# Earlier first list and row tiles, a later third routing phase, and nine readerless products in a fused attention and two-layer MoE kernel

## The edit

- Before the first pivots, VectorE's constants (memsets, the prefix columns) move behind the first test's compares. `marks` computes what `close` needs from the found threshold ahead of the loop of `search`; `close` keeps the rest, and now has the running count of the list in it.
- In phase 0 the list's bases are computed within `close_list(0)`, ahead of phase 1's pivots; ScalarE makes the sides first, and VectorE `list_rows(0)` before phase 1's compares. The row tiles of slot 0 come one place earlier on every engine. Phase 1's pivots go to another bank.
- The first expert's w1 is loaded in two halves of its columns, its w2 only after the gather has landed; the stores that fill the padding of the second buffer move from the start to behind w1 and w2 of slot 1.
- `bounds(1)`, `search(1)` and `close(1)` move from ahead of slot 0 to behind its first hidden tile, and the rest of slot 0's routing (pivots, list, compares, counts of phase 2, row tiles of slot 1) moves later in the slot.
- Nine products of 512 columns, whose result nothing reads, stand between TensorE's row tiles and tests ahead of slot 0.

```diff
@@ -526,6 +526,16 @@
+def load_w1_halves(eng, sh, w1):
+    full = 2 * P
+    for h in range(2):
+        cols, landed = slice(h * F // 2, (h + 1) * F // 2), (sh.w1_first, sh.w1_in)[h]
+        eng.dma_start(sh.w1[:, 0:2, cols], w1[0:full, cols].rearrange("(j p) n -> p j n", p=P)).then_inc(landed, 16)
+        for half in (slice(0, P // 2), slice(P // 2, P)):
+            eng.dma_start(sh.w1[half, 2, cols], w1[full:DM, cols]).then_inc(landed, 16)
 W1LOAD, W2LOAD = 16 * 3, 16
...
@@ -534,7 +544,9 @@
-    if p == 0:
+    if s == 0 and p == 0:
+        act.wait_ge(sh.w1_first, W1LOAD)
+    elif p == (0 if s else FT // 2):
         act.wait_ge(sh.w1_in, s * W1LOAD + W1LOAD)
...
@@ -761,6 +773,10 @@
+        def pivot_bank(k, t):
+            return p_s if (k, t) == (1, 0) else p_a
         def work(n):
...
@@ -773,18 +789,31 @@
         def _(sp):
-            for e in range(NE):
-                rows = sh.xs2[e * REGION:e * REGION + CAP, :].rearrange("(j p) n -> p j n", p=P)
-                sp.dma_start(rows, pad[:, :, :].to_broadcast([P, CT, YW])).then_inc(padded, 16)
+            def pad_regions(regions):
+                for e in regions:
+                    rows = sh.xs2[e * REGION:e * REGION + CAP, :].rearrange("(j p) n -> p j n", p=P)
+                    sp.dma_start(rows, pad[:, :, :].to_broadcast([P, CT, YW])).then_inc(padded, 16)
             for k in range(NE):
...
                     sp.wait_ge(sh.w1_low, FT * k)
-                load_w1(sp, sh, a["moe_w1"][bass.ds(e, 1), :, :].rearrange("e k n -> (e k) n"))
+                w1 = a["moe_w1"][bass.ds(e, 1), :, :].rearrange("e k n -> (e k) n")
+                if k:
+                    load_w1(sp, sh, w1)
+                else:
+                    load_w1_halves(sp, sh, w1)
+                if k == 1:
+                    pad_regions(range(0, NE // 2))
                 if k:
                     sp.wait_ge(sh.w2_low, FT * k)
+                else:
+                    for x in raw_in[0]:
+                        sp.wait_ge(x, 16)
                 load_w2(sp, sh, a["moe_w2"][bass.ds(e, 1), :, :].rearrange("e k n -> (e k) n"))
+                if k == 1:
+                    pad_regions(range(NE // 2, NE))
             for s in range(2):
...
@@ -942,11 +971,14 @@
             pivot_row(0, 1)
+            sides(0)
             pivot_row(1)
-            sides(0)
-            high_w1(0, range(FT))
-            for j in range(CT):
-                row_tile(0, j)
+            high_w1(0, range(0, FT // 2))
+            row_tile(0, 0)
+            high_w1(0, range(FT // 2, 6))
+            row_tile(0, 1)
+            high_w1(0, range(6, FT))
+            row_tile(0, 2)
             begin(act, hh2_done, rh_done)
...
@@ -955,9 +987,9 @@
                         result(e - 1, f)
-                    if f == 4 and kn:
+                    if f == (4 if e else 5) and kn:
                         pivot_row(kn)
-                    if f == (4 if e + 2 < NE else 1) and e + 1 < NE:
+                    if f == ((4 if e else 5) if e + 2 < NE else 1) and e + 1 < NE:
                         sides(e + 1)
...
@@ -1034,21 +1066,12 @@
-            V.memset(un, 0.0)
-            V.memset(star_sum, 0.0)
-            V.memset(upper[:, :], BIG)
-            V.memset(ones_row[:, :], 1.0)
-            V.memset(half_t[:, :], 0.5)
-            V.memset(ones_p, 1.0)
-            V.memset(tiny[:, :], 1e-9)
-            V.tensor_copy(pivot[:, :], M[:, 0, 0:1])
-            for g in range(2):
-                V.tensor_scalar(prefix[:, g, NT:], slot_col[:, 0:1].to_broadcast([P, 2]), 0.5, None, ALU.mult)
             V.tensor_reduce(best[:, :], M[:, :, :], AX.X, ALU.max)
...
             V.tensor_copy(v[:, :], best[:, :])
+            V.memset(upper[:, :], BIG)
...
@@ -1123,10 +1146,18 @@
+            def marks():
+                V.tensor_scalar(same, eid[:, :], star[:, :], None, ALU.is_equal)
+                V.tensor_scalar(closing, order[:, :], star[:, :], NEG, ALU.is_equal, ALU.mult)
+                V.tensor_scalar(next_upper[:, :], lower[:, :], 1.0 + 2.0 ** -22, 1e-30, ALU.mult, ALU.add)
+                V.tensor_scalar(upper_b, lower[:, :], 1.0 - 2.0 ** -22, 1e-30, ALU.mult, ALU.add)
             def search(k):
...
                 a8 = above8[:, :, :].rearrange("p i c -> p (i c)").rearrange("p (c i) -> p c i", c=C8)
+                marks()
                 dve.reg_load(go, missed[0:1, 0:1].bitcast(I32))
...
@@ -1220,35 +1251,32 @@
                     V.scalar_tensor_tensor(v[:, :], tie[:, :], -BIG, v[:, :], ALU.mult, ALU.add)
+                    marks()
                     d()
...
             def close(k):
-                V.tensor_scalar(same, eid[:, :], star[:, :], None, ALU.is_equal)
-                V.tensor_scalar(closing, order[:, :], star[:, :], NEG, ALU.is_equal, ALU.mult)
+                d()
+                V.scalar_tensor_tensor(listed[:, :], v[:, :], lower[:, :], same, ALU.is_ge, ALU.mult)
                 V.tensor_scalar(order_i[0:1, k:k + 1], star[0:1, :], -1.0, float(NE), ALU.mult, ALU.add).then_inc(order_ready, 1)
                 V.tensor_tensor(star_sum, star_sum, star[:, :], ALU.add)
-                V.tensor_scalar(upper[:, :], lower[:, :], 1.0 + 2.0 ** -22, 1e-30, ALU.mult, ALU.add)
-                V.tensor_scalar(upper_b, lower[:, :], 1.0 - 2.0 ** -22, 1e-30, ALU.mult, ALU.add)
-                d()
-                V.scalar_tensor_tensor(listed[:, :], v[:, :], lower[:, :], same, ALU.is_ge, ALU.mult)
+                V.tensor_tensor(upper[:, :], next_upper[:, :], upper_b, ALU.max)
+                d()
+                V.tensor_tensor_scan(run[:, k % 2, :], ones_p, listed[:, :], 0.0, ALU.mult, ALU.add)
                 if k < NE - 2:
                     V.tensor_tensor(M[:, :, :], M[:, :, :], per_tile(closing), ALU.add)
-                    V.tensor_tensor(upper[:, :], upper[:, :], upper_b, ALU.max)
-                d()
+                d()
+                V.tensor_copy(n_run[:, k % 2:k % 2 + 1], run[:, k % 2, NT - 1:NT]).then_inc(run_ready, 1)
...
-                g = k % 2
                 V.scalar_tensor_tensor(un, listed[:, :], NEG, un, ALU.mult, ALU.add)
...
                     V.tensor_reduce(best[:, :], M[:, :, :], AX.X, ALU.max)
-                V.tensor_tensor_scan(run[:, g, :], ones_p, listed[:, :], 0.0, ALU.mult, ALU.add)
-                d()
-                if k < NE - 2:
+                    d()
                     V.tensor_tensor(v[:, :], best[:, :], un, ALU.add)
-                V.tensor_copy(n_run[:, g:g + 1], run[:, g, NT - 1:NT]).then_inc(run_ready, 1)
-                if k < NE - 2:
+                    if k == 0:
+                        list_bases(0)
                     d()
...
@@ -1346,8 +1375,16 @@
                 compare(0, i, 0)
+            V.memset(un, 0.0)
+            V.memset(star_sum, 0.0)
+            V.memset(ones_p, 1.0)
             reached(0, 0)
             first_bound(0)
+            V.memset(ones_row[:, :], 1.0)
+            V.memset(half_t[:, :], 0.5)
+            V.memset(tiny[:, :], 1e-9)
+            for g in range(2):
+                V.tensor_scalar(prefix[:, g, NT:], slot_col[:, 0:1].to_broadcast([P, 2]), 0.5, None, ALU.mult)
             for i in range(AC):
...
@@ -1357,21 +1394,16 @@
             choices()
-            list_bases(0)
-            compare(1, 0)
-            compare(1, 1)
             list_rows(0)
-            for i in range(2, AC):
+            for i in range(AC):
                 compare(1, i)
             reached(1)
+            row_tile(0, 0)
             first_bound(1)
-            row_tile(0, 0)
+            row_tile(0, 1)
             compare_few(1)
-            row_tile(0, 1)
+            row_tile(0, 2)
             reached_few(1)
-            row_tile(0, 2)
-            bounds(1)
-            search(1)
...
@@ -1431,43 +1463,56 @@
                 kc, kn = closes(e), opens(e)
-                if kc:
+                if kc and e:
                     close(kc)
-                elif e + 1 < NE:
+                elif e + 1 < NE and not kc:
                     list_bases(e + 1)
                 low_hidden(e, 0)
+                if e == 0:
+                    bounds(1)
+                    search(1)
+                    close(1)
+                    low_hidden(e, 1)
                 if kc:
...
                     remaining(NE - 1)
-                low_hidden(e, 1)
+                if e:
+                    low_hidden(e, 1)
                 low_hidden(e, 2)
...
                     route(e - 1, slice(0, CT), p_s[:, 0:CT * NE])
-                if kc:
+                if kc and e:
                     list_bases(kc)
-                elif e + 1 < NE:
+                elif e + 1 < NE and not kc:
                     list_rows(e + 1)
-                if kn:
+                if kn and e:
                     compare(kn, 0)
                 low_hidden(e, 4)
-                if kn:
+                if kn and e:
                     compare(kn, 1)
                 low_hidden(e, 5)
```

(58 more changed lines are left out.)

## The program it belongs to

```python
def _moe_ref(x, w_gate, w1, w2):                       # N, D, E, F = 3072, 320, 8, 1024
    logits = x @ w_gate
    order = np.argsort(-logits.flatten())
    assigned, counts = -np.ones(N), np.zeros(E)
    for idx in order:                                  # best (token, expert) pairs first
        tok, e = idx // E, idx % E
        if assigned[tok] >= 0 or counts[e] >= N // E:  # an expert is full at 384 tokens
            continue
        assigned[tok] = e; counts[e] += 1
    for e in range(E):
        out[assigned == e] = np.maximum(x[assigned == e] @ w1[e], 0.0) @ w2[e]

def reference(...):
    attn_out = _attn_ref(...)                          # gated recurrent attention, 4 x 8 heads, 768 x 40
    x = attn_out.transpose(0, 2, 1, 3).reshape(3072, 320)
    x = _moe_ref(x, ...)
    return _moe2_ref(x, ...)                           # argmax expert of 8 per token, scaled by its softmax
```

## Baseline

| what | us |
|---|---|
| time, median of 3 runs | 750.67 (748.88 to 751.15) |
| time of the profiled execution | 752.21 |
| span of the profile | 750.5 |
| TensorE matmul busy | 682.6 (91%) |
| VectorE busy | 487.9 (65%) |
| GpSimd busy | 404.7 (54%) |
| ScalarE busy | 292.2 (39%) |
| TensorE busy in 195 to 240 (nine stretches of 5 us) | 24.7 of 45, granted clock 0.50 |

### One profiled run, no edit

The page is one execution under the profiler, slowest core; times in us unless marked ns, Lnnn a source line. Parts: engine busy times, 40 slices in busy tenths (PEclk is TensorE's granted clock), DMA queues, the critical chain, the costliest instruction groups (busy, mean ns, idle before and its releaser), DMA issues.

```text
span 750.5 us, 16499 instructions
## 1 busy us (share of the span) xinstructions
PE 682.6 (91%) x5111; PEld 646.5 (86%) x5111; DVE 487.9 (65%) x1460; ACT 292.2 (39%) x762; POOL 404.7 (54%) x550
## 2 busy tenths in 40 slices
PE   0899999999647999999999999997999999999994
PEld 0799999999426898998999999897999999999994
DVE  5899999999565666768674554464363674647641
ACT  4423223222003553544545454533242652625620
POOL 8778878787106746664767667425050334334321
PEclk9999999999655999999999999997799999999998
DMA  8976766762464424335343454548353157163310
GB/s 276 251 188 187 193 181 186 195 184 64 146 186 136 139 86 129 117 117 168 112 129 106 126 186 143 164 139 258 125 158 96 64 155 231 53 190 98 122 37 20
DMA packets 99642, 109.58 MB, mean 146 GB/s; under 512 B 39053, under 2 KB 83726, under 8 KB 99568
## 3 DMA queue, kind: packets, MB, share of 16 engines
q1 hardware_dynamic: 88384, 84.27, 39.5%
q0 software_dynamic: 4080, 12.61, 5.2%
q10 hardware_dynamic: 7104, 11.80, 4.7%
HBM read 89.45 MB, written 20.02 MB: 146 GB/s over the span
## 4 chain that ended last, share of the span: by engine, by line
PE 53%; DVE 6%; issue 3%; DMA 3%; DVEq 3%; ACT 2%; SPq 1%; POOL 1%; POOLq 0%
PE bank L597 6%; PE bank L598 6%; PE bank L599 6%; PE bank L607 4%; PE bank L609 4%; PE bank L608 4%; PE bank L1720 3%; PE bank L601 3%; PE bank L600 3%; PE bank L1722 3%; PE bank L1721 3%; PE bank L576 3%; DMA parts_raw<-rows 2%; PE bank L1568 2%; DVEq L1293 1%
## 5 line engine op out<-in xcount | busy, mean ns | idle before, releaser
L560 POOL TENSOR_TENSOR parts_w2l<-all_w,parts_w2h 128x320 fp32r<-128x320 f32 x128 | 111.0, 890 | 124.2 <-ACT parts_w2h L547 123.9
L620 DVE SCALAR_TENSOR_TENSOR l_hl<-bank,l_hh 128x384 fp32r<-128x384 f32 (+1 forms) x168 | 82.6, 493 | 109.4 <-ACT l_hh L616 108.6
L616 ACT ACTIVATE l_hh<-bank 128x384 fp32r<-128x384 f32 (+1 forms) x168 | 73.7, 439 | 174.2 <-PE bank L601 174.0
L597 PE MATMUL bank<-l_xh,parts_w1h 128*128 128x384 f32 x256 | 92.1, 360 | 2.8 <-DVE l_xh L590 1.7
L598 PE MATMUL bank<-l_xl,parts_w1h 128*128 128x384 f32 x256 | 86.9, 339 | 0.0
L599 PE MATMUL bank<-l_xh,parts_w1l 128*128 128x384 f32 x256 | 86.8, 339 | 0.0
L607 PE MATMUL bank<-parts_w2h,l_hh 128*128 128x320 f32 x208 | 67.9, 326 | 0.0
L608 PE MATMUL bank<-parts_w2l,l_hh 128*128 128x320 f32 x208 | 65.2, 313 | 0.0
L609 PE MATMUL bank<-parts_w2h,l_hl 128*128 128x320 f32 x208 | 65.2, 313 | 0.0
L1720 PE MATMUL bank<-parts_w2h,l_hh 128*128 128x320 f32 x192 | 65.1, 339 | 0.0
L554 POOL TENSOR_TENSOR parts_w1l<-all_w,parts_w1h 128x384 fp32r<-128x384 f32 x64 | 62.1, 1005 | 0.2
(11 more groups left out here) (257 smaller groups left out, 1799.2 us busy)
## 6 DMA issues: line engine op xcount, KB each, us to landing
all_w<-in_moe_w SPq DMA_DIRECT2D x16, 1024.0 KB, 5.8
all_w<-in_moe_w SPq DMA_DIRECT2D x10, 1280.0 KB, 6.3
all_w<-in_moe_w SPq DMA_DIRECT2D x32, 256.0 KB, 6.4
all_w<-in_moe_w ACTq DMA_DIRECT2D x6, 1280.0 KB, 8.4
att_kT<-in_kT SPq DMA_DIRECT2D x24, 256.0 KB, 2.7
att_qD<-in_qT SPq DMA_DIRECT2D x48, 128.0 KB, 3.1
att_qT<-in_qT SPq DMA_DIRECT2D x24, 256.0 KB, 3.0
rows<-tok_pad SPq DMA_DIRECT2D x8, 483.0 KB, 8.0
```

The costliest lines, as they stand in the source:

```text
L560: ops.tensor_tensor(sh.w2l[:, r, p, :], sh.w2[:, p, :], sh.w2h[:, r, p, :].bitcast(FP), ALU.subtract).then_inc(sh.w2_low, 1)
L597: T.matmul(dst, sh.w1h[:, r, k, f], xh[:, k, :], start=k == 0, stop=False)
L616: return nc.scalar.activation(hh, src, ACT.Relu)
L620: return nc.vector.scalar_tensor_tensor(hl, src, 0.0, hh.bitcast(FP), ALU.max, ALU.subtract)
```

## On the chip

The edit cost 0.97% of the run time.

The changed kernel takes 757.75 us (median of 6 runs, 754.19 to 764.65) against 751.06 us (6 runs, 748.88 to 759.47) before: ratio 1.0097, 95% interval 1.0057 to 1.0136, slower by 1%. The runs of both kernels fall into two groups some 8 us apart (one run of six of the kernel before, two of the changed one are in the upper group), and the profiled execution of the changed kernel, 764.65 us with a span of 762.8, is of the upper one.

The account below looks back on a forecast made before the run. TensorE was taken as nearly always busy from 250 us on, so the change is worth what the first slot ends earlier: 2.1 + 2.7 - 0.4 - 1.6 = 2.8 us, giving 747.9 us, in 744.8 to 751.0.

Parts of the forecast that it names:

- The front: Ahead of slot 0: phase 1's test ends about 2.1 us earlier, the way to the first up product stays about the same.
- The clock: Slot 0's first up products: TensorE, kept busy, has the full clock when they begin, 2.7 us won.
- More idle in the up products: Slot 0's second hidden tile, now holding phase 1's bounds, search and closing: about 0.4 us more idle than 1.15.
- GpSimd's last low parts and the last row tile: Slot 0's down products: list no earlier, so w2's last two low parts and last row tile late, about 1.6 us.
- The strongest way to the other side: Late second gather beside padding stores holds slot 1's row tiles some 5 us, clock falls: 753 us; chance of slower 0.12.

## Review

### Why the prediction was wrong

Times marked "after the copy" are counted from VectorE's last copy of the logits, which ends attention. Slot 0 and slot 1 are the first two experts. The forecast was 2.8 us less: 2.1 from an earlier start of slot 0, 2.7 from the clock, less 0.4 for more idle time in the up products and 1.6 for late low parts and a late last row tile. Measured were 6.7 us more.

- **The front: right.** I expected the first expert 2.1 us earlier (constants and closing off VectorE's way, the list ahead of the compares). It begins 2.7 us earlier: 36.1 against 38.8 us after the copy. The test that should end 2.1 us earlier ends 1.9 earlier, and the way from there to the first up product, forecast as unchanged, is 0.8 shorter.
- **The clock: right, the gain a little too large.** I expected TensorE to be at full clock (2.4 GHz, granted 1.00) when the up products begin, worth 2.7 us. The products run at 0.17 us from the second one on, where they ran at 0.32 for 5.4 us before; the first 16 take 3.2 us instead of 5.3, so 2.1 us are won. Without the nine readerless products (in a variant where GpSimd doesn't stall) the granted clock of the 10 us around the start is 0.56 instead of 0.96 and slot 1 starts 2.1 us later.
- **More idle in the up products, 0.4 us: right.** TensorE waits 0.61, 0.43 and 0.49 us for hidden tiles, together 0.4 more than the 1.15 before. The stage shrinks by 1.3 us, 0.4 less than the clock's 2.1 and this idle time give; the code products that moved into it and the restarts behind three waits instead of one are there, not priced one by one.
- **GpSimd's last low parts and the last row tile, 1.6 us: the step that failed, by its size.** I expected GpSimd's last two low parts of w2 and the last row tile to come late by 1.6 us in all. The mechanism was named, but it cost 7.7 us: 4.74 us of standing, about 1.7 us of half clock behind it (nine down products in 2.7 instead of 1.5 us, and 24 counting products in 2.03 instead of 1.51), and 1.28 us for the last row tile. The down products as a whole take 8.2 us longer. I had not laid the times side by side. The list is complete at 53.5 us after the copy (53.2 before), and TensorE reaches the first product that needs the seventh low part at 53.5 too. Behind the list come 3.7 us of issuing three gathers on GpSimd and 0.9 us for the part. In the kernel before the same 4 us of issuing were hidden: TensorE's down products began 4 us later relative to the list, and 24 counting products of 1.45 us, which the change moved further back, stood ahead of the seventh step. And a stall of that length brought TensorE down to 1.2 GHz (granted clock 0.66 over the next 5 us), which no term of the sum had.
- **The main cause of the measured outcome** is this order in slot 0: the routing pieces of slot 1's list are late while everything else is early, and GpSimd, which works in program order, holds two low parts of w2 behind the gather that waits for the list. With the third routing phase and the routing pieces of slot 0 alone put back where they stood, the list is complete at 48.8 us after the copy instead of 53.5, the wait for the low part is gone, and the kernel took 750.31 us against 752.68 before. The same pair with the padding stores at the start: 748.57 us against 751.55 before with the pieces put back, 757.52 against 752.68 with the late pieces kept; slot 0 took 29.3 us in the one trace and 37.8 in the other. Which of the pieces matters (bounds, search and closing behind the first hidden tile, or the list's products behind the last up tile) was not separated.
- **The strongest way to the other side, as I had put it** (the gather, beside the padding stores, holds the row tiles by 5 us): not what happened in the changed kernel, where the gathers landed in 3.0 to 3.3 us and no row tile of slot 1 waited for rows. With the stores back at the start the stall was the same, 4.75 us. The late gather does exist elsewhere. Beside the padding stores it took up to 7.0 us to land with the routing pieces put back, where the list was early enough to hide it. With GpSimd making all low parts first it took 8.45 us, and 7.00 us with the stores at the start, beside the load of w2 that the eighth part lets go, and TensorE waited 3.2 and 1.7 us for rows. The Trainium skill, DMA: Bandwidth & Descriptors, "Issuing engines are not separate DMA queues", says that transfers started by different engines run on the same 16 DMA engines and interleave; the traces agree, with 8.45 and 7.00 us against 3.2 in the kernel before, where the load is issued after the gathers.
- **The size at the end.** The two traces account for 3.1 us from the copy to the end; the medians differ by 6.7. Without the three executions above 759 us the medians are 756.7 and 751.0, so 5.7 us apart. Of the 2.6 us between that and the traces, 1.2 are that the traced execution of the kernel before (752.21 us) is above its median, and another 1.2 that the changed one, less its 9.16 us in attention, is at 755.5 and so below; what makes executions differ by so much stays open.

### What to carry to other kernels

When one engine's stage is pulled forward, lay out for every helper engine that works in program order the time at which each of its inputs is ready and the time at which its product is needed: a wait that cost nothing is paid in full once the consumer arrives earlier, together with all the issuing that stands behind it. Swapping the two pieces isn't free either: here the piece that moved ahead let go of a large load, and beside it the gather took 7.00 us to land instead of 3.2. And a stall of TensorE of about 5 us should be priced with the slow products that follow it, a third more here.

### What the runs showed of the hardware

- In the traced execution of the changed kernel TensorE was slow in attention while its records show a granted clock of 1.00. Products of the scores (line 460), in 28 to 44 us of the kernel before and of the changed kernel (duration of one in ns, least, median and most):

```profile
L460 PE MATMUL bank<-att_qD,att_kT x19: 379/379/436, 29.6 to 44.0; 128*128 128x256 f32 x19
```

```profile
L460 PE MATMUL bank<-att_qD,att_kT x10: 634/634/742, 27.6 to 40.7; 128*128 128x256 f32 x10
```

  Four of them in a row take 2.02 us against 1.08, so the rate is near the lower level, and 9.16 us are gone by the end of the stage. The traced execution of the changed kernel with the routing pieces put back and the padding stores at the start shows the same (634 ns, logits copy at 206.52). Why these executions run so is open. The Trainium skill, TensorE: Matmul & The Clock Gate, "Seeing it yourself", warns that clock events in traces have been unreliable; this agrees: 634 ns stands beside a granted 1.00. Durations, not the clock column, tell such a stretch.
- Three gathers of 128 rows each cost GpSimd 3.7 to 4.0 us of issuing in the traces of the kernel before and of the changed one, longer than four low parts of w2 at 0.87 us.
- One VectorE compare of 128x512 took 4.75 us instead of 0.69, once (with the routing pieces put back), with padding stores in the queues. With the stores at the start it wasn't seen in one trace. Its cause is open.
